# Attention and two expert layers on one core: the first expert layer's last pair of blocks written out, and the attention's masks and sinks made before its first half tile

## The chip, the cores and the metric

One core of a Trainium2 chip runs the whole program in one launch. The metric is device microseconds (us), lower is better. Engines: TensorE (PE; its weight loads are listed as PEld), VectorE (DVE), ScalarE (ACT), GpSimd (POOL) and SyncE (SP), which here only issues DMAs. All inputs and outputs are float32; the large products are made of three fp32r products each (high by high, high by low, low by high parts).

## The reference

```python
# q, k, v: (2, 8, 768, 64); n_sink = 4, window = 128
scores = (q @ k.T) / 8
keep = (pos_k < n_sink) | ((pos_q - pos_k >= 0) & (pos_q - pos_k < window))
a = softmax(where(keep, scores, -1e9));  x = a @ v      # -> (1536, 512)
# expert layer 1: 8 experts, 512 -> 1024 -> 512, each token to one expert
e_idx = argmax(x @ w_gate + modality_bias[modality_id])
out[t] = gate_w[t] * (relu(x[t] @ w1[e_idx[t]]) @ w2[e_idx[t]])
# expert layer 2: every expert on every token, weighted by P
P = exp(logits - max), then 8 rounds of row and column scaling
out = sum_e P[:, e] * (relu(x @ w1[e]) @ w2[e])
```

With these inputs three experts of the first layer get tokens (4, 743 and 789), which makes 1 + 6 + 7 = 14 blocks of up to 128 tokens.

## The kernel before

The program has three stages, one behind the other, and each engine has its own instruction stream, in which the order is written out by hand. Semaphores order the streams.

**Attention.** The 12 tiles of 128 queries (2 sequences of 6) are each taken in two halves of 4 heads, so there are 24 half tiles, numbered n = 0 to 23 here. For each n:
- T(n), PE L1581: q and k of the half tile are transposed (4 transposes into bank 7). It waits for the tile's loads; SP loads tile m (q, k, v, L442) once T(2m-3) is done.
- E(n), ACT L774 to L781: two copies out of bank 7 (qT, kT) and two roundings to the high parts; R(n), DVE L1065 and L1066 (`qk_lo`): the low parts.
- S(n), PE L1596 and L1609: 12 products for the scores, then the products with the sink keys (the first 4 keys).
- M(n), DVE L1107 to L1116 (`mask_max`): masks as a minimum with `sinkcap` and `cap`, row maximum, its negative.
- X(n), ACT L791 (`exps`): four exponentials; P(n), PE L1626 and L1632: transposes of the probabilities; then ACT L798 copies them out (`pT`) and DVE L1120 the sinks' part (`sinkT`).
- V(n), PE L1661 and L1667 (`values`): products with the values. It shares bank 7 with T, and so waits for E of the last T.

The streams are skewed. In step s PE does S(s+2), T(s+3), P(s), V(s-1); ACT does X(s+1), E(s+3), the `pT` copy of s; DVE does M(s+2), R(s+3), the `sinkT` copy of s, and the division of s-1 (L1125 to L1130). Before the steps come T(0), T(1), S(0), T(2), S(1) with fillers between them: `keep_busy(n)` (L1676) issues n transposes of the identity, whose results nobody reads. The masks `cap` are made by `caps(j)` (L1088, L1091) for one tile place j at a time, on DVE: caps(0) ahead of M(0), caps(1) to caps(5) in the first five steps. `k_sink` holds the sink keys for each of six pairs of tiles; POOL copies the pair's slice into `k_cur` (L633), from which S reads. Four pairs of DVE copies make the first `k_cur` (L1075, L1077), and 12 copies fill `k_sink` behind M(0) (L1142). SP loads the sinks' values (L458, 16 DMAs) between tile 1 and tile 2.

**First expert layer.** Tokens are gathered in blocks; a table `tab` in SBUF tells each engine how many blocks there are (`total`, here 14) and whose weights a block takes. All engines run a loop over `PAIRS` = 10 pairs of blocks, of which those with 2i < total do work: here 7 pairs run and 3 are skipped by a branch. For each block of a pair PE does `transpose_h` (L1859, the hidden rows of this block), `transpose_x` (L1830, inputs of the block after the next), `product1` (L1850, hidden rows of the NEXT block, 24 products of 512 columns) and `product2` (L1872, output of this block, 24 products). ACT rounds `hT_hi` (L890), DVE makes `hT_lo` (L1387), for which `product2` waits; in the loop `product1` of the next block lies between. In the last pair the second `product1` is that of block 14, which doesn't exist. DVE scales the output (L1404), POOL scatters it to DRAM (L702), waits for it, and lets SP load all rows again (L555).

**Second expert layer.** DVE combines the loaded rows (L1416 to L1419), PE transposes them (L1915), ACT rounds (L933), DVE makes the rests (`x2_rest`, L1424). Rows 0 and 1 of these go to two sets of banks, row 2 to the first set again, so its transposes wait for the first rest. `up` (L1982) then starts once the third rest is there, and from about 490 us on PE runs `up` and `down` (L2007) without a gap to the end.

## Time and profile before

| | us |
|---|---|
| median of three runs | 1416.26 (1414.23 to 1416.57) |
| the profiled execution | 1414.62 |
| its span in the profile | 1412.9 |
| PE busy, share of the span | 97% |
| share of PE in the chain that ended last | 91% |
| attention: last `values` on PE begins | 147 |
| first expert layer: first product to last | 188.5 to 369.4 |
| `product1` and `product2` run | 15 and 14 times |
| first `up` of the second layer | 396.2 |

The profiled execution lies 1.7 us above its span and 1.6 us below the median of the three runs. The profile has a page of totals, the chain of work that ended last (followed back from the last instruction), a timeline of every engine, and a table of stretches with each engine's busy time and the TensorE clock that was granted, as a share of 2.4 GHz (0.50 is 1.2 GHz).

### The profile page before, as it was taken

The page shows a single profiled execution, that of the slowest core. Times are in us where ns is not written, and L with a number is a line of the kernel's source. Part 1 is how long each engine was busy: PE and PEld are TensorE (multiplying, and loading weights), DVE is VectorE, ACT ScalarE, POOL GpSimd, SP SyncE. Part 2 cuts the span into 40 slices and gives each one's busy share as a digit, 9 for nine tenths or more (in the row PEclk, how much of TensorE's full clock was granted, in tenths as well). Part 3 has the DMA queues.
Part 4 walks back from the last instruction along what each step waited for, and adds up shares of the span by engine and source line. Part 5 has one row for each costly group of instructions (what it writes and reads, how often), then busy time and mean ns, then how long its engine had stood idle before and what let it go on. Part 6 is the DMA issues. An engine that isn't in the chain of part 4 may idle for free.

```text
span 1412.9 us, 21627 instructions
## 1 busy us (share of the span) xinstructions
PE 1374.8 (97%) x7463; PEld 1223.6 (87%) x7464; DVE 714.5 (51%) x1326; ACT 452.6 (32%) x870; POOL 417.6 (30%) x635
## 2 busy tenths in 40 slices
PE   8999989999689999999999999999999999999999
PEld 7999678888588788889998888999888899998888
DVE  7887572242364644444554444455444445544444
ACT  4888431242243342222232222223222222322121
POOL 2121022222430514324150532415052241505320
PEclk9999999999889999999999999999999999999999
DMA  5441353121300110101011110101100010111001
GB/s 109 90 114 54 136 200 113 45 74 45 141 30 16 41 35 31 30 31 30 31 42 45 31 30 30 30 30 42 43 34 30 30 30 30 34 47 38 30 30 59
DMA packets 95805, 74.38 MB, mean 53 GB/s; under 512 B 43408, under 2 KB 76176, under 8 KB 95760
## 3 DMA queue, kind: packets, MB, share of 16 engines
q1 hardware_dynamic: 90144, 65.35, 15.0%
q0 software_dynamic: 2576, 8.39, 1.7%
q8 instruction: 26, 0.43, 0.1%
q10 hardware_dynamic: 3040, 0.06, 0.1%
q14 instruction: 19, 0.16, 0.0%
HBM read 63.30 MB, written 10.49 MB: 52 GB/s over the span
## 4 chain that ended last, share of the span: by engine, by line
PE 91%; DVE 5%; DMA 1%; issue 1%; POOL 1%; ACT 1%; SPq 0%; POOLq 0%; DVEq 0%; ACTq 0%
PE ps L2007 36%; PE ps L1982 32%; PE ps L1850 6%; PE ps L1872 5%; PE ps L1667 2%; PE ps L1626 1%; PE ps L1596 1%; PE ps L1859 1%; PE ps L1784 1%; PE ps L1609 1%; PE ps L1661 1%; PE ps L1581 1%; PE ps L1915 1%; DMA v_all<-in_v_dram 1%; PE ps L1830 1%
## 5 line engine op out<-in xcount | busy, mean ns | idle before, releaser
L1982 PE MATMUL ps<-x_hi,w_hi 128*128 128x384 f32 x896 | 301.9, 337 | 4.7 <-DVE x_lo L1424 3.8
L1506 DVE SCALAR_TENSOR_TENSOR acc<-ps,mix,acc 128x512 f32<-128x512 f32 x180 | 135.1, 751 | 329.2 <-PE ps L2007 329.2
L1982 PE MATMUL ps<-x_hi,w_lo 128*128 128x384 f32 x896 | 300.8, 336 | 0.0
L1982 PE MATMUL ps<-x_lo,w_hi 128*128 128x384 f32 x896 | 300.7, 336 | 0.0
L2007 PE MATMUL ps<-w_hi,h_hi 128*128 128x512 f32 x768 | 300.0, 391 | 0.0
L2007 PE MATMUL ps<-w_hi,h_lo 128*128 128x512 f32 x768 | 299.7, 390 | 0.0
L2007 PE MATMUL ps<-w_lo,h_hi 128*128 128x512 f32 x768 | 299.5, 390 | 0.0
L734 POOL TENSOR_TENSOR w_lo<-w_raw,w_hi 128x256 fp32r<-128x256 f32 x224 | 159.0, 745 | 90.3 <-ACT w_hi L919 90.3
L1982 PEld LDWEIGHTS ps<-x_hi,w_hi 128*128 128x128 f32 x896 | 169.1, 189 | 7.5 <-DVE x_lo L1424 4.2
L2007 PEld LDWEIGHTS ps<-w_hi,h_hi 128*128 128x128 f32 x768 | 144.2, 188 | 32.9 <-DVE h_lo L1466 5.0
L2007 PEld LDWEIGHTS ps<-w_hi,h_lo 128*128 128x128 f32 x768 | 144.1, 188 | 30.5
L1982 PEld LDWEIGHTS ps<-x_lo,w_hi 128*128 128x128 f32 x896 | 169.1, 189 | 1.2
L1982 PEld LDWEIGHTS ps<-x_hi,w_lo 128*128 128x128 f32 x896 | 169.0, 189 | 0.0
L2007 PEld LDWEIGHTS ps<-w_lo,h_hi 128*128 128x128 f32 x768 | 144.2, 188 | 27.8
L721 POOL TENSOR_TENSOR w_raw<-w_raw 128x256 f32<-128x256 f32 x32 | 23.7, 741 | 455.9 <-DMA w_raw<-in_moe_w_dram 448.5
L941 ACT ACTIVATE t_u<-ps 128x384 f32<-128x384 f32 x64 | 31.5, 492 | 311.9 <-PE ps L1982 311.8
L741 POOL TENSOR_TENSOR w_lo<-w_raw,w_hi 128x512 fp32r<-128x512 f32 x64 | 89.8, 1413 | 47.6 <-ACT w_hi L928 47.6
L919 ACT ACTIVATE w_hi<-w_raw 128x896 fp32r<-128x896 f32 x64 | 57.2, 942 | 123.6 <-POOL w_raw L729 123.6
L1466 DVE SCALAR_TENSOR_TENSOR h_lo<-t_u,h_hi 128x384 fp32r<-128x384 f32 x128 | 87.8, 686 | 6.1
L605 POOL TENSOR_TENSOR hold_words<-ones 128x1 f32<-128x1 f32 x81 | 16.6, 205 | 228.5 <-DVE y_blk L1404 132.3
L948 ACT ACTIVATE h_hi<-ps 128x384 fp32r<-128x384 f32 x64 | 31.5, 492 | 158.7 <-PE ps L1982 158.7
L1872 PE MATMUL ps<-wsplit,hT_hi 128*128 x224 | 69.0, 389 | 0.0
(280 smaller groups left out, 1796.9 us busy)
## 6 DMA issues: line engine op xcount, KB each, us to landing
w_raw<-in_moe_w_dram SPq DMA_DIRECT2D x64, 256.0 KB, 2.9
w_raw<-in_moe_w_dram SPq DMA_DIRECT2D x16, 1024.0 KB, 5.3
stage<-in_moe_w_dram SPq DMA_DIRECT2D x8, 1024.0 KB, 7.8
first_raw<-in_moe_w_dram SPq DMA_DIRECT2D x4, 1024.0 KB, 8.4
q_raw<-in_q_dram SPq DMA_DIRECT2D x12, 256.0 KB, 3.3
k_raw<-in_k_dram SPq DMA_DIRECT2D x12, 256.0 KB, 4.2
v_all<-in_v_dram SPq DMA_DIRECT2D x12, 256.0 KB, 4.6
x_rows_dram<-x_rows SPq DMA_DIRECT2D x12, 256.0 KB, 3.7
```

What stands on the lines that cost most here:

```text
L734: last = pool.tensor_tensor(w1_lo[:, j, o, :], w1_raw[:, j, o, :], w1_hi[:, j, o, :], ALU.subtract)
L741: last = pool.tensor_tensor(w2_lo[:, c, :], w2_raw[:, c, :], w2_hi[:, c, :], ALU.subtract)
L919: act.activation(w_out[:, n * 896:(n + 1) * 896], w_raw[:, n * 896:(n + 1) * 896], ACT.Copy) \
L941: act.activation(t_u2[:, g % 2, :], ps[:, 0, 0:CT], ACT.Copy).then_inc(p1_copied, 1)
L948: act.activation(h2_hi[:, j, 0, 0, :], ps[:, 0, 0:CT], ACT.Relu).then_inc(c11_rounded, 1)
L1466: dve.scalar_tensor_tensor(out=h2_lo[:, j, a, b, :], in0=src, scalar=0.0, in1=h2_hi[:, j, a, b, :], op0=ALU.max, op1=ALU.subtract).then_in ...
L1506: dve.scalar_tensor_tensor(out=acc[:, m, :], in0=ps[:, 4 + t % 3, :], scalar=mix_flat[:, bass.ds(e + m * (E + 1), 1)], in1=acc[:, m, :], o ...
L1667: last = pe.matmul(ps[:, 7, l * D:(l + 1) * D], pT[:, par, (2 * l + t) * PART:(2 * l + t + 1) * PART], v_use[:, t, o:o + D], start=False, ...
L1850: last = pe.matmul(ps[:, fc, :], x_part[:, par, ks], wsplit[:, bass.ds(slot + (w_part + kc * F + fc * 512), 512)], start=(kc == 0 and n == ...
L1872: last = pe.matmul(ps[:, 4 + par, :], h_part[:, ks], wsplit[:, bass.ds(slot + (w_part + KD * F + kc * DM), DM)], start=(kc == 0 and n == 0 ...
L1982: last = pe.matmul(ps[:, bank, 0:CT], w_part[:, j, w, ks], x_part[:, x, k, cols], start=(opens and k == 0 and n == 0), stop=(k == 1 and n ...
L2007: last = pe.matmul(ps[:, 4 + t % 3, :], h_part[:, j, a, t // 3, ts], w_part[:, 2 * j + a, :], start=(j == 0 and a == 0 and n == 0), stop=( ...
```

## The change

First expert layer: a new table entry `TAB_L` (total - 1) gives the last block, and half of it the last pair. On PE, ACT, DVE and POOL the loop goes over 9 pairs instead of 10 and runs those with i < last_pair (here 6 run, 3 are skipped); the last pair is written out behind the loop, without `transpose_x`, `x_round`, `x_lo` and `gather_x`, and without the second `product1`, `hidden` and chunk splits. In the place of that product PE gets 14 fillers, and behind the last `product2` 90 more.

Attention: all masks are made at once, four planes instead of twelve, right after the two scalars are there, which now have a semaphore of their own (before, DVE waited for all six small loads). `k_sink` has one copy for each sequence, is filled by two DVE copies and read by S itself, so `k_cur` and POOL's copies go. `v_sink` has one copy for each sequence. The values have semaphores of their own, and tile 0's and 1's are loaded behind q and k of tile 1. T, E and R run one half tile further ahead: in step s they are those of s+4; in the first step ACT does E(4) before X(1). A filler of 14 becomes one of 18 behind T(3), and the filler of 12 with its wait (`masked`) in the first step goes.

```diff
-                for src, dst in ((q, q_raw[:, m % 2, :]), (k, k_raw[:, m % 2, :]), (v, v_all[:, m, :])):
+                for src, dst in ((q, q_raw[:, m % 2, :]), (k, k_raw[:, m % 2, :])):
...
             load_tile(1)
+            load_values(0)
+            load_values(1)
             sp.wait_ge(sinks_zeroed, 1)
...
-                        dst = v_sink[l * SINKS:(l + 1) * SINKS, b * JT // 2:(b + 1) * JT // 2, half, l * D:(l + 1) * D]
-                        sp.dma_start(dst, v[b, head_of(half, l), 0:SINKS, :].unsqueeze(1)
-                                     .to_broadcast([SINKS, JT // 2, D])).then_inc(sink_values_loaded, 16)
+                        sp.dma_start(v_sink[l * SINKS:(l + 1) * SINKS, b, half, l * D:(l + 1) * D],
+                                     v[b, head_of(half, l), 0:SINKS, :]).then_inc(sink_values_loaded, 16)
...
-            with pool.Fori(0, PAIRS) as i:
-                with pool.If(i * 2 < total):
+            with pool.Fori(0, PAIRS - 1) as i:
+                with pool.If(i < last_pair):
...
+            for c in range(2):
+                scatter_y(last_pair, c, last_pair * 4 + (c + 2))
...
-            for c in range(3):
+            for c in range(4):
                 qk_evacuate(0, c)
...
+                    if begin and c == 0:
+                        qk_evacuate(i, c + 4)
                     if not (final and c + 1 >= 4):
                         exps(i, c + 1)
-                    if not (final and c + 3 >= 4):
-                        qk_evacuate(i, c + 3)
+                    if not (final or (begin and c == 0)):
+                        qk_evacuate(i, c + 4)
                     p_evacuate(i, c)
...
-            dve.wait_ge(small_loaded, 16 * 6)
+            dve.wait_ge(scalars_loaded, 16 * 2)
...
+            for par in range(2):
+                link(dve.scalar_tensor_tensor(out=okj[:, par, :], in0=keyi[:, par, :], scalar=scal[:, 4 + par:5 + par],
+                                              in1=okay[:, par, :], op0=ALU.is_ge, op1=ALU.mult))
+            link(dve.tensor_scalar(cap[:, 0:2, :], okj[:, :, :], KEEP - MASKED, MASKED, ALU.mult, ALU.add))
+            link(dve.tensor_scalar(cap[:, 2:4, :], okay[:, :, :], KEEP - MASKED, MASKED, ALU.mult, ALU.add))
+
+            qk_lo(0, 0)
...
             mask_max(0, 0)
-
-            for b in range(B):
-                for h in range(2):
-                    rows = slice(h * D, (h + 1) * D)
-                    src = ps[rows, 5, b * 4 * SINKS:(b + 1) * 4 * SINKS].rearrange("p (a s) -> p a s", a=HH)
-                    for i in range(JT // 2):
-                        last = dve.tensor_copy(k_sink[rows, b * JT // 2 + i, :, h * SINKS:(h + 1) * SINKS], src)
-            last.then_inc(sinks_ready, 1)
             qk_lo(0, 2)
             mask_max(0, 1)
-            caps(1)
+            qk_lo(0, 3)
...
-            keep_busy(14, 4)
+            transpose_qk(0, 3)
+            keep_busy(18, 4)
...
-                    if not (final and c + 3 >= 4):
-                        transpose_qk(i, c + 3)
+                    if not final:
+                        transpose_qk(i, c + 4)
                     transpose_p(i, c, last_masked=(final and c + 2 >= 4))
-                    if begin and c == 0:
-
-                        pe.wait_ge(masked, 2)
-                        keep_busy(12, 2)
...
-            with pe.Fori(0, PAIRS) as i:
-                with pe.If(i * 2 < total):
+            with pe.Fori(0, PAIRS - 1) as i:
+                with pe.If(i < last_pair):
                     for c in range(2):
...
+            transpose_h(last_pair * 2 + 1)
+            product1(1, last_pair * 2 + 1, last_pair * 2 + 2)
+            product2(0, last_pair * 2, last_pair * 2 + 1)
+            transpose_h(last_pair * 2 + 2)
+            keep_busy(14, 0)
+            product2(1, last_pair * 2 + 1, last_pair * 2 + 2)
+            keep_busy(90, 0)
```

The order on PE around the second block of a pair, before (in the loop; `wsplit` holds the expert's split weights, `hid` the hidden rows, `xr` the gathered inputs; of the two products the first rows stand):

```order
L1859 MATMUL ps<-ident,hid 128x128 x8
L1830 MATMUL ps<-ident,xr 128x128 x4
L1837 ISA
L1837 TENSOR_LOAD tab
L1837 ISA x2
L1843 REGISTER_ALU
L1845 ISA
L1850 REGISTER_ALU
L1850 ISA
L1850 MATMUL ps<-wsplit,xT_hi 128x512
```

and after, in the last pair:

```order
L1868 MATMUL ps<-ident,hid 128x128 x8
L1689 MATMUL ps<-ident 128x128 x14
L1846 TENSOR_LOAD tab
L1846 ISA x2
L1877 ISA
L1881 REGISTER_ALU
L1881 ISA
L1881 MATMUL ps<-wsplit,hT_hi 128x512
```

Between the transposes of the hidden rows and `product2` (L1881 is its new line) there are now 14 fillers, where `transpose_x` and a whole `product1` stood.

The order on DVE from M(0) on, before (`k_sink` copies, then R(2), M(1), caps(1)):

```order
L1116 TENSOR_SCALAR negmax<-maxs 128x4
L1142 COPY k_sink<-ps 64x4x4 x12
L1065 TENSOR_TENSOR qs_lo<-qT,qs_hi 128x256
L1066 TENSOR_TENSOR ks_lo<-kT,ks_hi 128x2x128
L1107 TENSOR_TENSOR sc<-ps,sinkcap 128x4x4
L1110 TENSOR_TENSOR sc<-ps,cap 128x4x256
L1114 TENSOR_REDUCE maxs<-sc 128x4
L1116 TENSOR_SCALAR negmax<-maxs 128x4
L1088 SCALAR_TENSOR_TENSOR okj<-keyi,scal,okay 128x256
L1091 TENSOR_SCALAR cap<-okj 128x256 x2
```

and after:

```order
L1126 TENSOR_SCALAR negmax<-maxs 128x4
L1081 TENSOR_TENSOR qs_lo<-qT,qs_hi 128x256
L1082 TENSOR_TENSOR ks_lo<-kT,ks_hi 128x2x128
L1116 TENSOR_TENSOR sc<-ps,sinkcap 128x4x4
L1120 TENSOR_TENSOR sc<-ps,cap 128x4x256
L1124 TENSOR_REDUCE maxs<-sc 128x4
L1126 TENSOR_SCALAR negmax<-maxs 128x4
L1081 TENSOR_TENSOR qs_lo<-qT,qs_hi 128x256
L1082 TENSOR_TENSOR ks_lo<-kT,ks_hi 128x2x128
```

The 12 copies and the masks of caps(1) are gone from between the first M steps; R(3) stands where caps(1) was. On ACT, the order behind X(0) is now E(4), X(1), `pT` copy:

```order
L796 ACTIVATE pr,psums<-sc,negmax 128x260 x4
L779 ACTIVATE qT<-ps 128x256
L781 ACTIVATE kT<-ps 128x256
L785 ACTIVATE qs_hi<-qT 128x256
L786 ACTIVATE ks_hi<-kT 128x2x128
L796 ACTIVATE pr,psums<-sc,negmax 128x260 x4
L803 ACTIVATE pT<-ps 128x1024
```

where X(0) and X(1) stood side by side, with E(3) behind them.

## Rows read from the trace of the kernel before

**Rows 1.** The chain in time order (start us, us, what): the second `product1`, last pair.

```profile
358.49 5.49 PE ps L1850 x24
```

**Rows 2.** Timeline, first 35 us: start us, us, engine, operation, [idle before <-releaser].

```profile
1.82 7.47 PE L1676 MATMUL ps<-ident 128*128 128x128 f32 x48 [1.82 <-POOL ident L574]
...
9.47 0.17 DVE L1046 CAST scal<-scal_i 128x4 f32<-128x4 int32 x1 [3.79 <-DMA ids<-in_moe_modality_id_dram]
...
9.66 0.44 PE L1581 MATMUL ps<-ident,q_raw 128*128 128x128 f32 x2 [0.37 <-DMA v_all<-in_v_dram]
...
13.88 0.39 PE L1596 MATMUL ps<-ks_hi,qs_hi 64*128 64x256 f32 x2 [0.46 <-DVE k_cur L1077]
...
16.93 0.58 SPq L442 DMA_DIRECT2D k_raw<-in_k_dram  x1
...
17.31 0.17 DVE L1107 TENSOR_TENSOR sc<-ps,sinkcap 128x16 f32<-128x16 f32 x1
...
19.99 1.41 DVE L1142 COPY k_sink<-ps 64x16 f32<-64x16 f32 x12
...
25.04 0.51 ACT L791 ACTIVATE pr<-sc,negmax 128x260 f32<-128x260 f32 x1 [2.83 <-DVE negmax L1116]
...
27.04 0.36 ACT L774 ACTIVATE qT<-ps 128x256 f32<-128x256 f32 x1
...
28.33 1.00 ACT L798 ACTIVATE pT<-ps 128x1024 f32<-128x1024 f32 x1
...
34.83 0.39 PE L1596 MATMUL ps<-ks_hi,qs_hi 64*128 64x256 f32 x2
```

**Rows 3.** Line L442, 16 to 22 us: the three loads of tile 2, issue to landing.

```profile
DMA to landing us min/median/max: 3.3/4.0/4.8
```

**Rows 4.** Timeline of later steps: S(7) starts, S(23) starts, then P(22).

```profile
51.05 0.40 PE L1596 MATMUL ps<-ks_hi,qs_hi 64*128 64x256 f32 x2
...
133.08 0.39 PE L1596 MATMUL ps<-ks_hi,qs_hi 64*128 64x256 f32 x2
...
137.75 1.06 PE L1626 MATMUL ps<-ident,pr 128*128 128x128 f32 x8
```

**Rows 5.** Timeline: a filler of 14, the last pair's second block, the second layer's first transposes.

```profile
18.00 1.73 PE L1676 MATMUL ps<-ident 128*128 128x128 f32 x14
...
357.78 0.47 PEld L1830 LDWEIGHTS ps<-ident,xr 128*128 128x128 f32 x4
...
358.09 1.02 ACT L890 ACTIVATE hT_hi<-ps 128x1024 fp32r<-128x1024 f32 x1 [5.29 <-PE ps L1859]
...
359.14 1.23 DVE L1387 TENSOR_TENSOR hT_lo<-ps,hT_hi 128x1024 fp32r<-128x1024 f32 x1 [0.99 <-ACT hT_hi L890]
...
363.59 0.41 PEld L1872 LDWEIGHTS ps<-wsplit,hT_hi 128*128 128x128 f32 x2
...
380.35 1.94 PE L1915 MATMUL ps<-ident,y_rows 128*128 128x128 f32 x8 [10.94 <-DVE comb_a L1419]
```

**Rows 6.** Stretches: length, busy PE PEld DVE ACT POOL, granted clock, DMA, GB/s.

```profile
386.00:389.20 3.20, 0.01 (x1) 0.01 (x1) 3.17 (x4) 1.66 (x1) 2.45 (x3) 0.86 0.42 163
389.20:396.20 7.00, 3.22 (x14) 2.84 (x14) 3.83 (x3) 3.34 (x3) 0.30 (x1) 0.50 0.00 0
396.20:401.90 5.70, 5.65 (x18) 5.65 (x19) 3.81 (x5) 1.01 (x2) 5.70 (x8) 0.50 0.00 0
...
23.00:29.70 6.70, 6.70 (x35) 6.12 (x33) 6.49 (x14) 4.63 (x15) 1.31 (x3) 0.50 0.58 113
```

**Rows 7.** Line L1872: register operations of PE's sequencer, and weight loads (first to last start).

```profile
L1872 PEldq FUSED_REGOPS  x224: 46/46/60, 202.0 to 364.7; - x112
L1872 PEld LDWEIGHTS ps<-wsplit,hT_hi x224: 187/188/188, 204.4 to 368.6; 128*128 128x128 f32 x112
```

**Rows 8.** DMA queues from 221 to 374 us (queue, kind: packets, MB, share); all that had packets.

```profile
q0 software_dynamic: 2007, 6.57, 12.3%
q1 hardware_dynamic: 2112, 1.05, 2.4%
```

More of the change, by code:

```diff
@@ L885, in _, with hT_round @@
             act.wait_ge(w_split, 4)
-            with act.Fori(0, PAIRS) as i:
-                with act.If(i * 2 < total):
+            last_block = act.value_load(tab[0:1, TAB_L:TAB_L + 1], min_val=TILES - 1, max_val=MAXB - 1)
+            last_pair = act.snap(last_block >> 1, min_val=TILES // 2 - 1, max_val=PAIRS - 1)
+            def hT_round(i, c):
+                act.wait_ge(hT_done, i * 2 + (c + 1))
+                act.activation(hT_hi[:, :], banks(2, 2), ACT.Copy).then_inc(hT_rounded, 1)
@@ new lines, in round_chunks @@
+            def round_chunks(i, c, n0):
+                before_x = act.value_load(tab[0:1, bass.ds(i * 2 + (TAB_P + c), 1)], min_val=0, max_val=E)
+                next_x = act.value_load(tab[0:1, bass.ds(i * 2 + (TAB_P + c + 1), 1)], min_val=0, max_val=E)
+                with act.If(next_x > before_x):
+                    with act.If(experts > next_x):
+                        slot = act.snap((next_x & 1) * (2 * WSZ), min_val=0, max_val=2 * WSZ)
+                        for n in (n0, n0 + 1):
+                            act.wait_ge(stage_loaded[n], before_x * 16 + 16)
+                            act.activation(wsplit[:, bass.ds(slot + n * CH, CH)], stage[:, n, :],
+                                           ACT.Copy).then_inc(w_hi, 1)
@@ L888, in _ @@
+            with act.Fori(0, PAIRS - 1) as i:
+                with act.If(i < last_pair):
                     for c in range(2):
-                        act.wait_ge(hT_done, i * 2 + (c + 1))
-                        act.activation(hT_hi[:, :], banks(2, 2), ACT.Copy).then_inc(hT_rounded, 1)
+                        hT_round(i, c)
                         x_round(c, i * 2 + (c + 3))
-                        before_x = act.value_load(tab[0:1, bass.ds(i * 2 + (TAB_P + c), 1)], min_val=0, max_val=E)
@@ L1058, in _ @@
             dve.tensor_copy(flag[:, :], flag_f[:, 3:4]).then_inc(flag_ready, 1)
-            for j in range(JT):
+            for j in range(2):
                 dve.tensor_scalar(scal[:, 4 + j:5 + j], scal[:, 2:3], float(-(j - 1) * PART), None, ALU.add)
@@ L1156, in dve_steps @@
                         x_evacuate(i, c - 1)
-                    if begin:
-                        caps(c + 2)
             dve_steps(0, begin=True)
@@ L1381, in _, with hT_rest @@
             link(dve.tensor_tensor(slot_gate[:, :], ps[:, 5, 24:48], slot_gate[:, :], ALU.add))
-            with dve.Fori(0, PAIRS) as i:
-                with dve.If(i * 2 < total):
+            last_block = dve.value_load(tab[0:1, TAB_L:TAB_L + 1], min_val=TILES - 1, max_val=MAXB - 1)
+            last_pair = dve.snap(last_block >> 1, min_val=TILES // 2 - 1, max_val=PAIRS - 1)
+            def hT_rest(i, c):
+                dve.wait_ge(hT_rounded, i * 2 + (c + 1))
+                dve.tensor_tensor(hT_lo[:, :], banks(2, 2), hT_hi[:, :], ALU.subtract).then_inc(hT_split, 1)
@@ L1387, in _ @@
[L1387 removed]
+                        hT_rest(i, c)
                         x_lo(c, i * 2 + (c + 3))
[L1390 to L1400 removed]
@@ L1603, in scores @@
                     pe.wait_ge(sinkT_ready, lin(i, 4, c - 2))
-                if c % 2 == 0 and (not isinstance(i, int) or 4 * i + c >= 4):
-                    pe.wait_ge(k_cur_ready, lin(i, 2, c // 2 - 1))
                 for a in range(2):
                     sink_out = ps[:, 6, 0:4 * SINKS].rearrange("p (h q s) -> p h q s", h=2, q=2)[:, :, a, :]
-                    last = pe.matmul(sink_out, qT[:, par, a, :], k_cur[:, (c // 2) % 2, 2 * half + a, :],
+                    last = pe.matmul(sink_out, qT[:, par, a, :], k_sink[:, (2 * i + c // 2) // JT, 2 * half + a, :],
                                      start=True, stop=True)
```

198 lines of the change are left out of this document (96 added, 102 removed).

## The prediction

> **What bounds the kernel now.** The page first: PE leads the chain of waits nearly everywhere, so I look for the stretches where PE works on nothing useful or follows another engine. The chain in order of time shows three. (a) The start: until about S(7) PE waits for masks, loads and exponentials. From there a step takes (133.08 - 51.05)/16 = 5.13 us, S(7) to S(23), and PE has no gap [rows 4]. (b) The last pair of the first expert layer: a whole `product1`, 5.49 us, for a block that doesn't exist, ahead of the last `product2` [rows 1]. (c) The join of the layers, where PE waits for DMA and then for DVE; its clock is at half speed there (0.50) [rows 6]. Behind the join every step is PE bound. So each us won in (a) or (b) should arrive at the end whole, since what follows starts from semaphores and not from a clock on the wall.
>
> **First expert layer.** In the second half of the last pair, the order was `transpose_h`, `transpose_x`, `product1`, `product2`. `transpose_x` starts at 357.78, which is where the next work after `transpose_h` can start, and `product2` loads its first weights at 363.59: 5.81 us lie between [rows 5]. Without that work `product2` waits for its operand: `hT_hi` is rounded from 358.09 (1.02), `hT_lo` made from 359.14 (1.23), so it is there at 360.37 [rows 5], and `product2` starts at about 360.4. That is 3.2 us less, not 5.8: the missing product had covered the rounding. The 14 fillers take 1.73 us [rows 5] and end at 359.5, before the operand is there; they cost nothing. The first half of the pair loses its `transpose_x`, 0.45 us (the 0.47 of the same row), and nothing waits there since `hT_lo` is made three us before its use. Sum: **3.6 us**.
>
> The scatter, its landing and the loading of the rows follow the last `product2` at the distance they had. The 90 fillers behind it, at 1.73/14 = 0.12 us each, take about 10.6 us (10.3 by the pitch without the last one's tail). Before, PE stood idle for 10.94 us ahead of the first transposes [rows 5]; so the fillers end 0.3 to 0.6 us before the rows are combined. If they ran over by a few tenths, the first rest on DVE would still not be later, as it waits for three combinations of DVE's own. They cost nothing; what they might gain is a rival below. TAB_L adds one short DVE operation behind the list of blocks (0.17 us, as the first cast [rows 2]); gathers, which don't need it, lead there: 0 to 0.2 us, taken as 0.1.
>
> The three skipped iterations now come before the last pair instead of behind it. PE's sequencer does its last register operation of a `product2` at 364.7, while the last weights are loaded at 368.6 [rows 7], so it is 3.9 us ahead of the array: that hides three skips of up to 1.3 us each. ACT and DVE have idle time there; POOL too. I take 0, and keep it for the range.
> A rule of the skill speaks against this. In the trace no instruction packet moved from 221 to 374 us, through six loop-backs, the last pair and all three skips: two data queues are all there is [rows 8]. The Trainium skill (Runtime: NRT & Kernel Launch, Instruction fetch mechanics) says that a taken branch whose target is outside the two pages held forces a fetch before execution goes on. By the rule the six jumps of the three skips could each cost a fetch; by the rows the loop is resident and they cost none.
>
> **Attention, the start.** I move the events of before [rows 2] by what releases them.
> - T(0) waited for tile 0's values (0.37 us). The filler of 48 ends at 9.29 and now leads: T(0) at about 9.1, 0.5 earlier, and with it E(0), R(0), T(1).
> - DVE waited for the last small load (9.47). With the two scalars, which are issued 2 to 2.5 us earlier, it starts at about 5.5. It does 1.8 us of scalars and 3.8 us of masks (nine operations of 0.17 to 0.7), to 11.1; R(0) can begin at 11.2. The masks are hidden just so. If they ended 0.6 later it would cost nothing: S(0) follows a filler of 12 that ends at 12.7.
> - S(0), at 13.88 before (released by the `k_cur` copies), starts at 12.7. Its 16 products take 1.5 us, so M(0) starts at 14.2; it started at 17.31, because R(1) and the masks stood before it. **3.1 us**.
> - One M takes 2.75 us (17.31 to the copies at 19.99, less what overlaps) and one R 0.77. DVE then does M(0), R(2), M(1), R(3), M(2): 14.2 + 3 x 2.75 + 2 x 0.77 = 24.0. Gone are the 12 copies (1.41) and the masks of caps(1) (1.0).
> - ACT decides next. E(4) stands before X(1) and waits for tile 2. Its k is issued at 16.93 and lands 4.0 us later [rows 2, 3], at 20.9; SP's queue ahead has as many DMAs as before, so I leave it there. T(4) takes 0.7, E(4) 1.3 (27.04 to 28.33): 22.9 to 23.0. X(1) 2.0 (25.04 to 27.04): 25.0. `pT` copy 1.0: 26.0. X(2): 28.1. Half of E(5): 28.8. V(0) waits for that (bank 7). It starts at 28.9 and takes 2.2, so S(4) starts at 31.1. Before, S(4) started at 34.83 [rows 2]. **3.7 us**.
> - From S(4) to S(7) before took 51.05 - 34.83 = 16.22 us [rows 2, 4], DVE bound by the masks of caps(3) to caps(5) in these steps; now 3 x 5.13 = 15.4. **0.8 us**.
> - From S(7) on both are PE bound, but T is one half tile ahead, so one T less is left: step 21, which has none, took 137.75 - 133.08 = 4.67 against 5.13 [rows 4]. **0.5 us**.
>
> Sum **5.0 us**. From below: if tile 2's k comes 1 us later, 1 us less. From above: if it is there at 19.7, when PE is ready for it, 1.2 us more; then DVE's M(2) and the sinks' copy lead. POOL's work shrinks only (packs and the value copies keep their places), and its waits come late in the step as before.
>
> **Sum.** 5.0 + 3.6 - 0.1 = 8.5 us. From the profiled execution's own time, 1414.6, that gives 1406.1; from the median of the three runs, which is 1.6 higher, 1407.8. I take the middle, **1407.0**.
>
> **The rivals.**
> 1. *The 90 fillers carry the high clock into the second layer.* Before, the clock was back at full for the second row's transposes, PE then idled from 386.0 to 389.2, and the third row's transposes and the first `up` ran at 0.50 [rows 6]. If the clock survives, the third transposes win 1.6 us (3.22 busy at half speed) and `up` up to 2.85 (half of 5.70). Against it: the same idle time remains between, even longer by what the transposes win, and that idle time was enough to lose the clock before. With both 1402.6, with one about 1405. Chance 0.15.
> 2. *PE loses its clock in the first steps.* In my sequence PE idles twice for 1.7 us, before the sinks of S(3) (they wait for the first `sinkT` copy, at 25.1) and before V(0). Before, a gap of 2.5 us was followed by 6.7 us at 0.50 [rows 6]. At half speed P(1), V(0) and S(4) take 2 to 4 us more, of which some 2 lead. Then 1409. For it: the filler of 12 that stood in the first step is gone. Against: each gap is shorter than the one of before. Chance 0.17.
> 3. *The skips cost on PE.* Each of six jumps waits for a fetch. The nearest row for a small transfer is 3.3 us to landing [rows 3], so 6 x 3.3 = 19.8, less the 3.9 us of lead: 15.9 lost, against 8.5 won, 1407.0 + 15.9 = 1422.9. The kernel is slower once a jump costs over (8.5 + 3.9)/6 = 2.1 us. This is what the skill's rule would give. Against it stand the queues without instruction packets [rows 8]. Chance 0.04 (with a cost between, 1410 to 1415, another 0.03).
> 4. *Tile 2 comes late.* SP issues the values of tiles 0 and 1 and 16 sink DMAs before it. Each us of delay is a us of V(0). Should it eat the 5.0 us, k lands at 26; then 1412. Chance 0.05.
> 5. *The change doesn't do what it says*: if the number of blocks were odd, the product that goes would be another. The program runs `product1` 15 times and `product2` 14 times, so the number is even. I give it nothing.
>
> **How the numbers follow.** The forecast has 0.56, the rivals 0.15, 0.17, 0.07 and 0.05. The range takes in the first rival with both its gains (1402.6) and a tile 2 at 19.7 (1405.8), and on the other side the second with tile 2 a little late: 1402.5 to 1411. The clock also changes a little by chance where PE has short gaps, as at 187 us; that is within it. What a measurement can tell from no change is 0.2%, 2.8 us: on my scale, where no change is 1407.0 + 8.5 = 1415.5, faster means below 1412.7. That holds for the forecast and the first two rivals, 0.88, and for a part of the rest, so 0.91; same 0.05; slower 0.04.
>
> **What would show it.** In the profile after: T(0) without a wait for the values; M(0) near 14.2 and no mask operation behind it; E(4) on ACT released by PE near 21.6, which itself waited for a load of tile 2; V(0) near 28.9 and S(7) near 46.5 in place of 51.05; the last attention product 5 us earlier. In the last pair `product2` released by DVE `hT_lo`, 3.2 us earlier relative to its `transpose_h`; the fillers ending just before the first transposes of the second layer; the clock in the join. The forecast is wrong if S(4) to S(7) take more than 5.13 each, if PE has a gap before the last pair, or if the time between the last `product2` and the first `up` differs from 26.8 us.

## The result and the profile after

| | us |
|---|---|
| the changed kernel, median of 8 runs | 1407.99 (1405.15 to 1411.49) |
| the kernel before, median of 8 runs | 1414.49 (1412.60 to 1416.57) |
| ratio | 0.996, 95% interval 0.9949 to 0.997 |
| its profiled execution, and its span | 1408.68, 1406.9 |
| span of the profiled execution before | 1412.9 |

The change makes the kernel 6.5 us faster by the medians, and 6.0 us by the two spans. The forecast was 8.5 us and 1407.0. The runs of the changed kernel lie 6.3 us apart, those of the kernel before 4.0.

Four marks on PE split the 6.0 us of the two traces:

| mark | before | after | gained since the mark above |
|---|---|---|---|
| first product of the first layer | 188.48 | 186.66 | 1.8 |
| last `product2` starts | 363.81 | 358.39 | 3.6 |
| first `up` | 396.25 | 390.34 | 0.5 |
| end of the span | 1412.9 | 1406.9 | 0.1 |

So the first layer gave what was forecast (3.6), and the attention 1.8 to 2.0 in place of 5.0. The first steps, in the timeline after (start, length, engine, line, operation, [idle before <-releaser]), as [rows 2] was before:

```profile
9.64 0.38 PE L1599 MATMUL ps<-ident,q_raw 128*128 128x128 f32 x2
...
13.28 0.39 PE L1614 MATMUL ps<-ks_hi,qs_hi 64*128 64x256 f32 x2
...
14.84 0.17 DVE L1116 TENSOR_TENSOR sc<-ps,sinkcap 128x16 f32<-128x16 f32 x1 [0.89 <-PE ps L1626]
...
21.19 0.44 PE L1599 MATMUL ps<-ident,q_raw 128*128 128x128 f32 x2 [0.52 <-DMA k_raw<-in_k_dram]
...
21.88 0.38 ACT L779 ACTIVATE qT<-ps 128x256 f32<-128x256 f32 x1 [1.04 <-PE ps L1599]
...
25.35 0.58 PE L1626 MATMUL ps<-k_sink,qT 128*128 128x8 f32 x4 [1.61 <-DVE sinkT L1130]
...
28.75 0.70 PE L1674 MATMUL ps<-v_sink,sinkT 128*128 128x256 f32 x2 [1.29 <-ACT kT L781]
...
31.21 0.59 PE L1614 MATMUL ps<-ks_hi,qs_hi 64*128 64x256 f32 x2
...
39.37 0.39 PE L1614 MATMUL ps<-ks_hi,qs_hi 64*128 64x256 f32 x2
...
49.62 0.39 PE L1614 MATMUL ps<-ks_hi,qs_hi 64*128 64x256 f32 x2
```

T(0) no longer waits for the values, but at 9.64 it is no earlier than before (9.66), since the 48 fillers ahead of it took 7.99 us in place of 7.47. M(0) stands at 14.84 (17.31 before), 0.6 us later than predicted. T(4) waits for tile 2 and E(4) for T(4), V(0) is at 28.75 and S(4) at 31.21, these within 0.3 us of the prediction's steps. Then S(5) follows S(4) by 8.16 us, where later steps take 5.13. S(7) is only 1.4 us earlier than before [rows 4]. The stretches say why (columns: PE, PEld, DVE, ACT, POOL busy, granted clock, DMA share, GB/s):

```profile
26.00:31.00 5.00, 3.71 (x31) 3.30 (x29) 3.63 (x7) 4.97 (x17) 0.22 (x1) 0.99 0.80 157
31.00:38.00 7.00, 7.00 (x38) 6.40 (x38) 4.34 (x10) 3.99 (x12) 0.00 (x0) 0.52 0.03 5
38.00:42.00 4.00, 4.00 (x41) 3.80 (x41) 1.84 (x5) 2.30 (x10) 1.54 (x4) 1.00 0.00 0
```

From 31 to 38 us PE is busy without a gap, but at 0.52 of its clock (1.2 GHz): 38 records of products in 7 us, where 41 take 4 us afterwards. Before that it had stood idle for 0.52, 1.61 and 1.29 us.

The last pair, in the chain of waits in order of time (start, length, what):

```profile
354.82 0.89 PE ps L1868 x8
...
355.73 1.03 ACT hT_hi L898
...
356.79 1.24 DVE hT_lo L1390
...
358.39 5.72 PE ps L1881 x24
```

The same stretch and the join in PE's timeline:

```profile
355.53 1.69 PE L1689 MATMUL ps<-ident 128*128 128x128 f32 x14
...
363.94 9.99 PE L1689 MATMUL ps<-ident 128*128 128x128 f32 x90
...
374.32 1.09 PE L1928 MATMUL ps<-ident,y_rows 128*128 128x128 f32 x8 [0.40 <-DVE comb_a L1438]
...
383.30 1.94 PE L1928 MATMUL ps<-ident,y_rows 128*128 128x128 f32 x8 [3.75 <-DVE x_lo L1443]
...
390.34 0.69 PE L1995 MATMUL ps<-x_hi,w_hi 128*128 128x384 f32 x1 [3.81 <-DVE x_lo L1443]
```

The chain now goes through the rounding and the rest (`hT_hi`, `hT_lo`), where a whole product stood in [rows 1]. The 90 fillers end just before the first transposes, which are short now (1.09 for eight, 1.94 in [rows 5]); but after the wait of 3.75 us the third transposes are at 1.94 again.

### The profile page after: what moved, and what is told of

Read it like the earlier page. It is cut to its first block, busy times and chain, and to the rows that moved or that the text cites. A ratio compares the mean times of both kernels' runs of the same rounds, so it can differ in the third digit from the quotient of the medians.

```text
span 1406.9 us, 21704 instructions
## 1 busy us (share of the span) xinstructions
PE 1377.3 (98%) x7527; PEld 1227.1 (87%) x7528; DVE 705.2 (50%) x1289; ACT 450.7 (32%) x867; POOL 411.4 (29%) x607
## 4 chain that ended last, share of the span: by engine, by line
PE 92%; DVE 3%; SPq 1%; DMA 1%; ACT 1%; issue 1%; POOL 1%; POOLq 0%; DVEq 0%; ACTq 0%
PE ps L2020 37%; PE ps L1995 32%; PE ps L1859 6%; PE ps L1881 5%; PE ps L1680 3%; PE ps L1640 1%; PE ps L1614 1%; PE ps L1868 1%; PE ps L1674 1%; PE ps L1626 1%; PE ps L1793 1%; PE ps L1599 1%; PE ps L1928 1%; PE ps L1839 0%; SPq L465 0%
## 5 line engine op out<-in xcount | busy, mean ns | idle before, releaser
L2020 PEld LDWEIGHTS ps<-w_hi,h_lo 128*128 128x128 f32 x768 | 144.1, 188 | 30.6
L1881 PE MATMUL ps<-wsplit,hT_hi 128*128 x224 | 69.0, 389 | 1.2 <-DVE hT_lo L1390 1.2
```

Source lines behind the costliest of these rows:

```text
L1881: last = pe.matmul(ps[:, 4 + par, :], h_part[:, ks], wsplit[:, bass.ds(slot + (w_part + KD * F + kc * DM), DM)], start=(kc == 0 and n == 0 ...
L2020: last = pe.matmul(ps[:, 4 + t % 3, :], h_part[:, j, a, t // 3, ts], w_part[:, 2 * j + a, :], start=(j == 0 and a == 0 and n == 0), stop=( ...
```

## Experiments

Twelve programs ran (one of them the changed kernel itself once more), in three groups of four, each group on one chip with its own runs of the kernel before, whose medians were 1413.05, 1412.99 and 1412.85: times of different groups can be compared to some tenths of a us. The expectations count from the first medians, 1414.5 and 1408.0. The results are compared with the changed kernel's median of this series, 1406.93. Ratios are to the kernel before. "S(7)" and other marks are from each kernel's one trace.

### One part at a time

`layer_only` is the kernel before with the diff's part on the first layer (all hunks with `last_pair`, `TAB_L`, `scatter_y`, `keep_busy(14, 0)` and `keep_busy(90, 0)`); `attention_only` is the kernel before with all other hunks.

> The kernel before with the first expert layer's part alone (last pair written out, 14 and 90 fillers, TAB_L); attention as before. Theory: the last product2 starts 3.6 us earlier after the last attention product, whatever the attention does; less 0.3 for that product and with some 0.6 from the join, so 3.5 to 4.0 us below the kernel before (1410.5 to 1411.0 beside 1414.5). Rival (the two parts depend on each other, since the clock or the landing of the first gathers shifts): under 3.0 or over 4.5 us. The attention's times (S(4) 34.8, S(7) 51.05) stay where they were.

> The changed kernel with the loop over ten pairs and without the fillers of the last pair and the join, so the attention's part alone. Theory (half clock in the first steps): S(4) near 31.2, granted clock 0.50 for some 7 us after it, S(7) near 49.6, and about 2.0 to 2.5 us below the kernel before. If the clock is kept in this run, S(7) near 46.6 and 5.0 us. Rival (the sum was wrong in some other place, such as S(5) waiting for DVE or ACT): S(7) near 49.6 at a granted clock of 1.00.

`layer_only`: 1411.71 (1409.70 to 1413.09, 12 runs), ratio 0.9986 (0.9977 to 0.9994). `attention_only`: 1412.28 (1407.61 to 1415.56, 12 runs), ratio 0.9988 (0.9974 to 1.0002). Both are less than expected by the median, and they don't add up to the 6 us of both together.

The traces say what the medians hide. In `layer_only` the last `product2` starts 171.8 us after the first product of the layer, against 175.3 before and 171.7 in the changed kernel. The part does its 3.5 us there. Its trace is that of the fastest of its twelve runs. Where 2 us of the part went in the runs without a trace isn't known: the four runs with a mean clock of 0.995 took 1409.7 to 1410.4, the seven with 0.990 to 0.992 took 1411.5 to 1413.1, and one with 0.994 took 1412.4.

In `attention_only` the trace shows full clock after S(4), and S(7) at 46.19. Its stretches:

```profile
26.00:31.00 5.00, 4.32 (x36) 3.92 (x37) 3.73 (x8) 4.97 (x18) 0.22 (x1) 1.00 0.73 153
31.00:38.00 7.00, 7.00 (x69) 6.56 (x70) 5.53 (x15) 5.45 (x19) 1.54 (x4) 1.00 0.05 8
```

69 records in 7 us, where the changed kernel's trace had 38. The first product of the layer starts at 183.15, 5.3 us earlier than before. So the sum of 5.0 us holds when the clock stays. The 12 runs fall into two heaps: five at 1407.6 to 1409.8 (mean clock 0.989 to 0.993) and seven at 1412.2 to 1415.6 (0.983 to 0.986). This trace also lost 1.9 us again behind the attention. The row in PE's timeline:

```profile
191.01 1.74 PE L1856 MATMUL ps<-gate_hot,slot_hot 128*128 128x48 f32 x12 [1.11 <-DVE gate_hot L1353]
```

PE was through the first product sooner (its clock was higher there), DVE wasn't, and from 192 to 195 us, just behind the wait, the clock was 0.53.

### The changed kernel once more

> The changed kernel itself, unaltered, beside the others on one chip: its distribution over many runs and a second trace. Theory (the clock of PE in the first steps and in the join is granted by chance): a spread of 5 to 6 us against 2 to 3 us in a kernel whose gaps are filled, the quick runs with a mean granted clock of 0.991 or more, the slow ones 0.988 to 0.990, and S(7) near 46.6 or near 49.6 according to the clock after S(4). Rival (the loss of 3.0 us is fixed): S(7) near 49.6 again and every run within 1.5 us.

1406.93 (1403.73 to 1411.29, 12 runs), ratio 0.9956 (0.9944 to 0.9968). Seven runs with a mean clock of 0.991 or more took 1403.7 to 1407.8, five with 0.988 or 0.989 took 1408.8 to 1411.3. The trace is one of the latter (span 1409.0):

```profile
26.00:31.00 5.00, 4.33 (x17) 3.68 (x18) 3.11 (x6) 4.97 (x17) 0.22 (x1) 0.52 0.82 164
31.00:38.00 7.00, 7.00 (x39) 6.66 (x39) 2.81 (x6) 2.51 (x10) 0.00 (x0) 0.50 0.00 0
38.00:42.00 4.00, 4.00 (x30) 3.68 (x30) 1.91 (x8) 3.28 (x10) 0.34 (x2) 0.77 0.00 0
```

Here the clock fell already before 31 us, and S(7) is at 51.68, later than in the kernel before (51.05): the whole gain of the attention was gone. The same first steps thus bring all of the 5 us (`attention_only`), 2 us or nothing. The rival expectation, a fixed loss and runs within 1.5 us, falls.

### PE busy in the first steps

```diff
                     pe.wait_ge(masked, lin(i, 4, c - 1))
+                if isinstance(i, int) and 4 * i + c == 3:
+                    keep_busy(12, 2)
...
+                    if begin and c == 1:
+                        pe.wait_ge(masked, 3)
+                        keep_busy(10, 0)
                     if not (begin and c == 0):
                         values(i, c - 1, last_qk=final)
```

> The changed kernel with 12 fillers before the products of S(3) and 10 before V(0), so that PE works in the two gaps of 1.61 and 1.29 us of the first steps. Theory (it is the clock that took 3.0 of the 5.0 us): granted clock 1.00 from 31 to 38 us, S(4) still near 31.2, S(5) 5.1 us later, S(7) near 46.6 and the time 3.0 us below the changed kernel, 1405.0 beside 1408.0. Rival 1 (a clock that falls for another reason, such as what PE did before 20 us): 0.50 stays, time within 1 us of 1408. Rival 2 (S(4) to S(5) is long because of a wait): clock 1.00, S(7) still near 49.6. If the fillers run over, S(4) comes up to 0.5 us later.

The stretch behind S(4):

```profile
31.00:38.00 7.00, 7.00 (x68) 6.53 (x68) 5.39 (x15) 5.64 (x19) 1.54 (x4) 1.00 0.01 2
```

S(4) at 31.03, S(7) at 46.39: in the trace all as the theory had it, with nearly the same S(4) as after and 3.05 us gained behind it. The time: 1407.15 (1405.32 to 1407.72, 6 runs), ratio 0.9952 (0.9939 to 0.9965). The spread shrank from 7.6 to 2.4 us, and no run had a mean clock of less than 0.993; but the median is that of the changed kernel. In part that can be so because the changed kernel keeps its clock in about half of its runs too: the expected 3.0 us was measured from one trace that had lost it. But it isn't all. The fastest run here, 1405.32, is slower than the changed kernel's three fastest (1403.73 to 1404.64), at no lower a mean clock. In the trace `up` follows the end of the last `product2` by 27.5 us, where it is 26.2 in the changed kernel: the first transposes of the join waited 3.61 us here. Whether the fillers have to do with that was not tried.

### The order on ACT

```diff
-            act_steps(0, begin=True)
+            act_steps(0)
```

> The changed kernel with ACT doing X(1) before E(4) in the first step, as in all later ones. ACT then doesn't wait 1.04 us for T(4). Theory (ACT's row of exponentials and copies sets V(0), as in the prediction's steps): X(1) from 21.1, E(4) from 23.0, pT copy 24.3, X(2) to 27.3, half of E(5) to 28.0, V(0) at 28.0 in place of 28.75, the sinks of S(3) unchanged at 25.3; so a gap before V(0) of 0.5 us in place of 1.29, and 0.7 us gained, or 3.7 us if the shorter gap saves the clock. Rival (R(4) on DVE waits for E(4), then the sinkT copy and the sinks of S(3) come later by it): the sinks of S(3) at 25.8 or later, V(0) at 28.5 or later, nothing gained.

The two waits in PE's timeline:

```profile
24.45 0.58 PE L1626 MATMUL ps<-k_sink,qT 128*128 128x8 f32 x4 [1.22 <-DVE sinkT L1130]
...
26.79 0.70 PE L1674 MATMUL ps<-v_sink,sinkT 128*128 128x256 f32 x2 [0.29 <-ACT kT L781]
```

1404.28 (1403.12 to 1406.37, 6 runs), ratio 0.9934 (0.9920 to 0.9948). That is 2.7 us below the changed kernel, with intervals that barely overlap. V(0) came 1.96 us earlier than after, but S(0) stood 1.06 us earlier too (12.22), for a reason below. `no_90` (below), which has the changed kernel's first steps and the same S(0), has V(0) at 28.35: beside that the order gives 1.56 us, with 0.7 expected. That X(1) is done before E(4) is better in itself: with E(4) first, ACT waits for T(4), T(4) for tile 2, and an earlier start gives nothing. The gap before V(0) fell from 1.29 (in `no_90` too) to 0.29, and the clock stayed at 1.00; that it was the shorter gap that kept it is not shown, as other traces kept it with longer ones.

### Tile 2 earlier

```diff
+            sp.wait_ge(qk_transposed, 2)
+            load_tile(2)
             load_values(1)
             sp.wait_ge(sinks_zeroed, 1)
...
-                load_tile(m)
+                if m > 2:
+                    load_tile(m)
```

> The changed kernel with q and k of tile 2 loaded as soon as T(1) is done (11.5 to 12.5 us), ahead of the values of tile 1 and of the sinks' values; before, they were issued behind these at 16.6. In three traces of the changed kernel T(4) waited 0.52, 1.28 and 1.18 us for this load. Theory (tile 2 leads, and the gap it makes is one of three that cost the clock): T(4) without a wait, V(0) 0.5 us earlier where the clock is kept, and more runs keep it: median 0.5 to 3 us below the changed kernel. Rival (V(0) is led by ACT's other work, or the sinks' values come late instead, since V(0) waits for them): V(0) within 0.3 us or later, median within 1 us.

1407.62 (1404.15 to 1415.06, 12 runs), ratio 0.997 (0.9953 to 0.9986). T(4) has no wait in the trace and V(0) stands at 27.01, 1.3 us earlier than in `no_90` with the same S(0), so tile 2 did lead; but the median didn't move, and the runs spread over 10.9 us, wider than any other kernel's. The wait only moved: the sinks of S(3) waited 2.27 us in place of 1.61, and the clock was 0.54 from 26 to 29 us. Taking away one gap made a longer one behind it: the sinks of S(3) start at 24.29 here and in `no_90`, where PE waited 1.18 us for tile 2 and 0.95 there. A wait of 2.27 at this place doesn't settle the clock either: `attention_only` had the same, and kept it.

### The fillers of the last pair and of the join

`no_14` leaves `keep_busy(14, 0)` out, `no_90` leaves `keep_busy(90, 0)` out.

> The changed kernel without the 14 fillers before the last product2. Theory: PE then idles some 2.8 us there (1.17 and 1.69) while hT_hi and hT_lo are made; the last product2 starts no earlier, and its first products may run at 0.50. If the clock is kept: same time within 0.5 us. If it is lost: up to 2.8 us slower (half of 5.7 us of product2). Rival (the fillers make the operand late by holding the bank or the queue): product2 starts up to 0.3 us earlier.

> The changed kernel without the 90 fillers behind the last product2. Theory: PE idles 10 us instead; the first and second transposes of the join then run at 0.50 as before the change (1.94 and 1.63 in place of 1.09 and 0.82), but DVE's combinations lead there, so up starts 0.0 to 0.5 us later; the last product2 may be 0.3 us shorter. Net 0 to 0.5 us slower. Rival (the fillers also decide the clock at the first up, by what PE did before): up's first stretch at 0.50 for longer, 1.5 to 3 us slower. Second rival (the fillers load the chip and slow the last product2 or the DMAs): 0.3 to 1 us faster.

The last `product2` in the timeline of `no_14`:

```profile
354.84 0.72 PE L1881 MATMUL ps<-wsplit,hT_hi 128*128 x2 [2.67 <-DVE hT_lo L1390]
```

The first transposes of the join in that of `no_90`:

```profile
376.08 1.97 PE L1927 MATMUL ps<-ident,y_rows 128*128 128x128 f32 x8 [10.80 <-DVE comb_a L1438]
```

`no_14`: 1409.64 (1403.97 to 1412.82, 10 runs), ratio 0.9975 (0.9962 to 0.9988). In its trace PE waits 2.67 us in place of 1.17, the last `product2` starts 3.70 us after its `transpose_h` (3.73 after) and the clock stays at 1.00 behind it. The median is 2.7 us above the changed kernel's, with intervals that overlap: the 14 fillers cost nothing, and whether they save the clock in some runs is not settled. `no_90`: 1406.46 (1404.09 to 1411.84, 12 runs), ratio 0.9957 (0.9944 to 0.9970), the same as with them. The first transposes are slow again (1.97), yet the third are again led by DVE's first rest (a wait of 3.38 us), and `up` starts 26.8 us after the end of the last `product2`. With the fillers it is 26.2 in two traces of the changed kernel, 26.9 in `layer_only` and 27.5 in `warm_start`; in `attention_only`, which has none, 24.8. The 90 fillers gain nothing that can be measured.

### PE busy in the whole join

```diff
-            for i in range(3):
-                x2_combine(i)
-            for i in range(3):
-                x2_rest(i)
+            x2_combine(0)
+            x2_combine(1)
+            x2_rest(0)
+            x2_combine(2)
+            x2_rest(1)
+            x2_rest(2)
...
             for i in range(3):
+                if i == 2:
+                    pe.wait_ge(x2_split, 1)
+                    keep_busy(26, 0)
                 transpose_y(i)
+            pe.wait_ge(x2_split, 2)
+            keep_busy(28, 4)
             up(0, 0, 0)
```

> The changed kernel with PE busy in the join: DVE makes the first rest before it combines the third rows, which frees the first four banks for 26 fillers before the third transposes, and 28 more stand before the first up. Theory (the waits of 3.75 and 3.81 us there take the clock): granted clock 1.00 from 374 to 402 us, the third transposes 1.6 us shorter, up starts 1.5 us earlier and its first stretch runs at full clock, 2.9 us less: 3.5 to 4.5 us below the changed kernel. Rival 1 (one more DVE step ahead of the third combination delays the third transposes): up starts where it did, 2.9 us won. Rival 2 (the clock falls there whatever PE does): 0 to 1 us. In runs of the changed kernel that kept their clock by chance less is won.

PE's timeline of the join:

```profile
377.67 4.01 PE L1691 MATMUL ps<-ident 128*128 128x128 f32 x26
...
381.52 1.04 PE L1930 MATMUL ps<-ident,y_rows 128*128 128x128 f32 x8
...
387.03 0.44 PE L1997 MATMUL ps<-x_hi,w_hi 128*128 128x384 f32 x1 [0.76 <-DVE x_lo L1443]
```

1403.48 (1402.04 to 1407.42, 6 runs), ratio 0.994 (0.9924 to 0.9956): 3.5 us below the changed kernel, the lower end of what was expected. The third transposes take 1.04 in place of 1.94 and the first operation of `up` 0.44 in place of 0.69. The last `product2` ended at 361.1, so `up` follows by 25.9 us (26.2 after): little of the gain is in the start of `up`, most in its clock, and from the first `up` to the end of the span it is 1014.0 us in place of 1016.6. The clock was not full everywhere: behind a wait of 2.41 us before the second transposes it was 0.56 from 376 to 378.5 us and 0.82 from there to 382, so that the 26 fillers were slow themselves. So the first rival has a part in it: `up` comes only 0.3 us earlier, not 1.5.

### More skips

```diff
-            with pe.Fori(0, PAIRS - 1) as i:
+            with pe.Fori(0, PAIRS + 7) as i:
```

and the same on ACT.

> The changed kernel with the loop of the first expert layer going over 17 pairs instead of 9 on PE and ACT: 11 skipped iterations in place of 3, the work the same. Theory (a skip costs only a few instructions of the sequencer, and PE's is 3.9 us ahead): no change in the time from the end of the last looped product2 to the next transposes, the time within 1 us of the changed kernel, and no more instruction packets than there. Rival (each skip waits for a fetch): from 2.1 us a skip, 23 us less 3.9, so 19 us or more later. In between: at 0.5 us a skip, 5.5 less 3.9, 1.6 us.

The time was 1415.27 (1412.05 to 1418.58, 10 runs), 8.3 us above the changed kernel. The theory's "no change" is wrong, and so is the rival's size (its 2.1 us was the prediction's price of one jump, and a skip has two). The reading in between had the right form, with a price of 0.5 us that was too low. The loop's own line from 330 to 349 us (operation, count, duration in ns min/median/max, first and last start):

```profile
L1896 PEldq COMPARE_BRANCH  x12: 86/218/218, 338.7 to 347.1; - x12
```

Two pieces of the chain of waits:

```profile
342.80 4.65 issue
347.45 1.79 PE ps L1868 x8
```

Eleven skips take PE's sequencer from 338.7 to 347.1, 0.76 us each. It was 4.2 us ahead of the array (which ends at 342.80), so 4.2 of the 8.4 us were hidden and PE stood still for 4.65; the clock fell with that (1.79 for the transposes that take 0.89 after). The last `product2` starts 178.3 us after the first product, 6.5 later than after; 1.8 us of the median's 8.3 have no place in the trace. No instruction packet moved between 330 and 350 us; the first came at 352, 5 us behind the last jump, and in the trace of the changed kernel at 347, 6 us behind. So it is the branches' own time. In the changed kernel the three skips take 338.9 to 341.2, 2.3 us, and are hidden whole.

### All together

`combined` is `act_steps(0)`, 42 fillers at the start for 48, `keep_busy(8, 2)` where `warm_start` has 12, none before V(0), and the join of `warm_join2`. `combined2` adds the early load of tile 2.

> All that the runs so far point to: X(1) before E(4) on ACT, 42 fillers at the start in place of 48 (in the traces S(0) starts 3.63 us after T(0), and T(0) when those fillers end, 8.6 to 10.0), 8 fillers before S(3), and the join of the kernel with PE busy in it. Theory: S(0) at 12.0 to 12.4, V(0) near 26.8, S(7) near 44.5, clock 1.00 throughout the first steps and the join; 3.7 us below the changed kernel by the attention and 3.5 to 4.5 by the join, so near 1400.5 beside 1408.0. Rival (the gains are one and the same, since the clock's luck is what each gained): the join's gain alone, 1404.

> The combined kernel with the early load of tile 2 as well. In the combined kernel's trace T(4) waited 1.83 us for that load, P(0) and the 8 fillers behind it ran at half clock until 25 us, and V(0) started at 27.97 in place of 26.8. Theory: T(4) at 19.3, no half clock, V(0) at 26.4 to 26.8, S(7) near 44.2, 1.2 to 1.5 us below the combined kernel, near 1399. Rival (the sinks' values, now behind tile 2, or DVE lead V(0)): V(0) near 28, 1400.4.

Three stretches of `combined`:

```profile
31.00:35.00 4.00, 4.00 (x39) 3.76 (x35) 3.31 (x7) 3.25 (x10) 0.00 (x0) 1.00 0.22 42
...
382.00:390.00 8.00, 7.65 (x53) 7.41 (x52) 6.43 (x8) 4.10 (x7) 5.46 (x7) 1.00 0.01 2
390.00:396.00 6.00, 6.00 (x37) 6.00 (x36) 5.52 (x7) 3.38 (x7) 5.80 (x5) 1.00 0.00 1
```

Its T(4) in PE's timeline:

```profile
21.08 0.44 PE L1601 MATMUL ps<-ident,q_raw 128*128 128x128 f32 x2 [1.83 <-DMA k_raw<-in_k_dram]
```

`combined`: 1400.37 (1399.96 to 1401.59, 5 runs), ratio 0.9911 (0.9898 to 0.9924), with 1400.5 expected. As a gain it is 6.6 us below the changed kernel of the same group, where 7.5 were expected; the time agrees better because the changed kernel was itself 1.1 us faster here than in its first runs. Its slowest run is below the fastest of the changed kernel (1403.73), and the runs lie 1.6 us apart. It beats both kernels. V(0) came at 27.97 and not at 26.8, because T(4) waited 1.83 us for tile 2 and the clock was low behind that wait. `combined2` has S(7) at 44.20, as expected and 1.4 us before that of `combined`, yet 1401.11 (1400.05 to 1403.71, 6 runs), ratio 0.9914 (0.9899 to 0.9929): the gain was given back. Its trace loses 1.0 us more than that of `combined` between the first product and the last `product2`, and 1.2 more from there to `up` (26.0 against 24.8), where the second transposes wait 2.40 us and are at half clock. A part of the first stands in this row:

```profile
217.40 1.19 PE L1866 MATMUL ps<-wsplit,xT_hi 128*128 x4 [0.69 <-issue]
```

`exp_first`, `early_tile2` and `combined`, the other three traces in which the layer's first product starts before 183 us, have a wait of 0.27 to 0.51 us at that product too, at 217.3 to 217.8; those that come later have none. What stands there at a nearly fixed time was not looked into.

## Why the prediction was right, and where it was not

**The last pair (3.6 us): right, step by step.** The last `product2` starts 3.6 us earlier beyond what the attention gave, released by `hT_lo`; in all eleven traces with the new last pair and three skips it starts 171.3 to 172.8 us after the first product; in the two without it (before, `attention_only`) 175.3 and 177.2. Not 5.8, since the rounding that the missing product had covered is bare now. A little was left out: after a wait that `product2` takes 5.72 us, not 5.45.

**The skips (0, by the sequencer's lead of 3.9 us [rows 7]): right, and now with a price.** A skip costs 0.76 us, three 2.3 us. The prediction allowed up to 1.3 each. Here the trace and the Trainium skill (Runtime: NRT & Kernel Launch, Instruction fetch mechanics) differ, or the rule doesn't reach this loop: no instruction packet moved at the jumps, with three skips or with eleven. The third rival's way of losing time exists, but with the branches' own time in place of fetches, and from the sixth skip on.

**The attention (5.0 us): the steps were right, a term was mis-sized.** Up to S(4) the sum gave 3.7 us and the trace 3.6. T(0)'s 0.5 us did not come, and that cost nothing, for the first steps do not lead: in the seven traces with this order S(0) lies from 12.2 to 13.7, V(0) only from 28.25 to 28.83. The term that failed is "S(4) to S(7): 3 x 5.13 = 15.4 us": it took 18.4, at a clock of 0.52. This is the second rival, given 0.17 and "some 2 us"; it cost 3.0 in this trace and 5 in that of `after_again`. By its own words the prediction is wrong here: S(4) to S(7) took 6.14 us each, more than 5.13. What was wrong was the argument against it, that each gap is shorter than the one of before: a gap of 2.52 before had cost the clock, and gaps of 1.6 and 1.3 cost it too, in some runs. That gap stands in this row of the timeline before:

```profile
22.25 0.39 PE L1596 MATMUL ps<-ks_hi,qs_hi 64*128 64x256 f32 x2 [2.52 <-DVE ks_lo L1066]
```

In the seven traces S(7) is at 46.2, 46.6 and 46.6 where the clock was full behind S(4), and at 49.1, 49.6, 50.8 and 51.7 where it wasn't. The 5.0 us were the price with the clock kept, and that is only some half of the runs.

**The join: no gain from the 90 fillers, as forecast.** The first rival did not come true. The high clock was carried up to 382 us, and lost in the wait of 3.75 us: it fell between 382 and 384 us and was 0.50 from there to 396 (length, then PE, PEld, DVE, ACT, POOL busy, granted clock, DMA share, GB/s):

```profile
378.00:382.00 4.00, 1.55 (x14) 1.31 (x13) 3.93 (x5) 1.66 (x1) 4.00 (x6) 1.00 1.04 393
382.00:384.00 2.00, 0.70 (x4) 0.73 (x5) 2.00 (x2) 0.00 (x0) 1.22 (x2) 0.63 0.12 46
384.00:387.00 3.00, 2.53 (x12) 2.12 (x10) 1.09 (x1) 0.44 (x1) 0.00 (x0) 0.50 0.00 0
```

Other traces show a part of what the rival described, but not by the fillers: the third transposes took 1.06 to 1.07 us in `warm_start`, `no_14` and `attention_only`, and the last has none of them. The first 3 us of `up` were at 0.50 in all three. So the clock in the join, too, differs from run to run. From the start of the last `product2` to the first `up` 0.5 us was gained, which was not forecast (the prediction had called another time than 26.8 us there a sign of being wrong; it was 26.2). A part stands in DVE's combinations: the fourth of the first row takes 0.42 us after (it starts at 373.84, POOL's rests of the weights at 373.88) and 0.91 before (379.29, and POOL at 379.20). That POOL is the cause was not tried.

**Why the number came out within 1 us all the same.** The median is over runs that keep the clock and runs that don't; with the 5.0 us in about half of the runs and 0 to 2 in the others, 6 to 6.5 us is what is left of 8.5. That is an estimate, not shown. The gain was missed by 2.0 us, the time only by 1.0, and the difference is luck: the forecast counts from 1415.5, the middle between a single execution and a median of three, and the kernel before came out at 1414.49. The range (1402.5 to 1411.0) held the median, and 1403.7 to 1411.5 is what single runs gave.

**What stays open.** Why `layer_only` and `attention_only` together give 2.1 us by the medians, and the two parts in one kernel 6. The traces show the full gain of each in its place, but a trace is one run, and each stage has its own scatter (us):

| trace | S(7) | first product of the layer | from there to the last `product2` | from there to the first `up` | from there to the end |
|---|---|---|---|---|---|
| before | 51.1 | 188.5 | 175.3 | 32.4 | 1016.7 |
| after | 49.6 | 186.7 | 171.7 | 32.0 | 1016.6 |
| `after_again` | 51.7 | 188.7 | 171.7 | 31.9 | 1016.7 |
| `layer_only` | 50.7 | 188.2 | 171.8 | 32.6 | 1015.3 |
| `attention_only` | 46.2 | 183.2 | 177.2 | 30.4 | 1016.8 |
| `exp_first` | 44.5 | 181.5 | 172.6 | 31.9 | 1016.0 |
| `warm_join2` | 46.6 | 183.7 | 171.7 | 31.7 | 1014.0 |
| `combined` | 45.6 | 182.6 | 171.8 | 30.6 | 1013.9 |

In its trace `layer_only` has 1.4 of its 5.0 us from the last column, where its change does nothing; there the clock is back at full about 3 us after the first `up`, and in the trace before some 6. The wait at 217.4 is open as well, and so is the layer's first product: its first row takes 2.07 us, at a clock of 0.50, in all fourteen traces, and no kernel here filled the wait ahead of it.

## What to carry over

Where the engine that sets the time waits two or three times for a microsecond or so, price the stretch behind those waits at both levels of its clock, and expect the run's luck to decide: more than one trace is needed. Fillers that close such waits won 3.5 us in the join, and in `combined` they came with the smallest spread; in the first steps alone they narrowed the spread and left the median where it was. An edit that takes one wait away can make the next longer. A loop's skipped iterations are free only as long as the sequencer is ahead.

## What the runs showed of the hardware

- The same idle pattern can cost PE's clock or not. Of seven traces with one order of the first steps, four had 0.50 from 31 to 33 us, three 1.00. Two of them are nearly alike in their waits: `skips` waited 0.39, 1.76 and 1.20 us and fell to 0.50, `warm_join2` waited 0.30, 1.83 and 1.13 and kept 1.00. After, the fall came at 31.0, 2.2 us after PE was busy again (V(0), 28.75).
- The first 48 fillers took from 6.93 to 8.37 us in twelve traces, at a clock that the rows give as 1.00 throughout. Their pace is not even: from 3 us on each trace has 6 to 7 of them in a us and later 11 to 12, and this change comes near 4 us in `exp_first` and near 8 in `attention_only`. What decides that is not shown. After the change T(0) follows them directly, and S(0) by 3.63 us, so S(0) lay at 12.2 to 13.7; before, DVE's wait for loads hid this (13.88 and 13.69).
- A skipped iteration of a loop (compare, branch, register operations) takes 0.76 us of PE's sequencer, without an instruction packet.
